# Gated stage: low part of the last 64 mixing tokens stacked under the high part, and one v tile for the last rows of two batches

## The diff under test

Two things are done in the gated stage. In `mix`, the contraction tile of the last 64 tokens holds their high part in one half of the partitions and their low part in the other, and the matching tile of the mixing matrix holds its 64 rows twice (GpSimd copies them, in the first round in which it splits weights); two matmuls replace three. In `vees`, an even batch's padded last tile also takes the last 64 tokens of the next batch, and the odd batch has no last tile of its own. ScalarE and VectorE fill those columns for even batches, and two clears of the padding on VectorE go. The row of zeros that is stored for the experts' stage comes from another tile.

```diff
@@ GpSimd, weights(n) @@
                 if n == 0:
+                    pool.wait_ge(high_done, ST)
+                    nc.gpsimd.tensor_copy(wsg_h[BOTTOM, FULL, :], wsg_h[TOP, FULL, :].bitcast(F32)).then_inc(consts, 1)
+                    pool.wait_ge(low_done, ST)
+                    nc.gpsimd.tensor_copy(wsg_l[BOTTOM, FULL, :], wsg_l[TOP, FULL, :].bitcast(F32)).then_inc(consts, 1)
+                    pool.wait_ge(consts, 5)
@@ helpers @@
+        def vee_groups(b):
+            return [1] * ST if b % 2 == 0 else [1] * (FULL - 1) + [2]
+        def vn_rows(b, m):
+            return OWN[b % 2] if m == FULL else slice(0, P)
@@ ScalarE @@
             def x_high(b):
-                for cols in halves:
+                for n, cols in enumerate(halves):
+                    if n == 1 and b % 2 == 0:
+                        nc.scalar.copy(x_h[:, :, S:SP], xT[:, (b + 1) * KT:(b + 2) * KT, TAIL])
                     nc.scalar.copy(x_h[:, :, cols], xT[:, b * KT:(b + 1) * KT, cols]).then_inc(xh_done, 1)
...
                         act.wait_ge(vn_done, ST * b + m + 1)
-                        nc.scalar.copy(vn_h[:, m, :], vn[:, m, :]).then_inc(vnh_done, 1)
+                        rows = vn_rows(b, m)
+                        nc.scalar.copy(vn_h[rows, m, :], vn[rows, m, :]).then_inc(vnh_done, 1)
@@ VectorE @@
-            nc.vector.memset(x_h[:, :, S:SP].bitcast(F32), 0.0).then_inc(pads, 1)
-            nc.vector.memset(x_l[:, :, S:SP].bitcast(F32), 0.0).then_inc(pads, 1)
...
+                    if n == 1 and b % 2 == 0:
+                        nc.vector.tensor_sub(x_l[:, :, S:SP], xT[:, (b + 1) * KT:(b + 2) * KT, TAIL],
+                                             x_h[:, :, S:SP].bitcast(F32))
...
                 def low(m):
                     dve.wait_ge(vnh_done, ST * b + m + 1)
-                    nc.vector.tensor_sub(vn_l[:, m, :], vn[:, m, :], vn_h[:, m, :].bitcast(F32)).then_inc(vnl_done, 1)
+                    rows = vn_rows(b, m)
+                    dst = vn_l[:, m, :] if m < FULL else vn_h[OWN[1 - b % 2], m, :]
+                    nc.vector.tensor_sub(dst, vn[rows, m, :], vn_h[rows, m, :].bitcast(F32)).then_inc(vnl_done, 1)
@@ TensorE @@
             def vees(b, step, first=False):
-                for m in range(ST):
+                for m, groups in enumerate(vee_groups(b)):
...
             def mix(b):
+                pe.wait_ge(consts, 5)
                 pe.wait_ge(vnh_done, ST * (b + 1))
                 pe.wait_ge(vnl_done, ST * (b + 1))
                 for n in range(2 * KT):
                     free(MIX + n, b)
                     m = n % KT
-                    split_product(sbank[:, (MIX + n) % 4, 0:HALF], [(vn_h, vn_l, wsg_h, wsg_l)] * ST,
-                                  slice(P * m, P * (m + 1)), halves[n // KT]).then_inc(mixed_mm, 1)
+                    dst, lhs, rhs = sbank[:, (MIX + n) % 4, 0:HALF], slice(P * m, P * (m + 1)), halves[n // KT]
+                    nc.tensor.matmul(dst, vn_h[:, FULL, lhs], wsg_h[:, FULL, rhs], start=True, stop=False)
+                    nc.tensor.matmul(dst, vn_h[:, FULL, lhs], wsg_l[:, FULL, rhs], start=False, stop=False)
+                    split_product(dst, [(vn_h, vn_l, wsg_h, wsg_l)] * FULL, lhs, rhs, begun=True).then_inc(mixed_mm, 1)
```

More of the change, by code:

```diff
@@ L149, in moe_block @@
         vn_h = mb("vn_h", [P, ST, FF], F32R)
-        vn_l = mb("vn_l", [P, ST, FF], F32R)
+        vn_l = mb("vn_l", [P, FULL, FF], F32R)
         g_h = mb("g_h", [P, KT, S], F32R)
@@ L1006, in _ @@
                 sp.dma_start(bsg[:, :], b_sg.rearrange("(a n) -> a n", a=1).broadcast_to([P, S])).then_inc(bsg_in, 16)
[L1008 to L1011, removed]
+            sp.wait_ge(pads, 1)
+            sp.dma_start(x2_dram[TOK:TOK + 1, :].rearrange("o (a n) -> (o a) n", n=P - LAST),
+                         logT[0:DM // (P - LAST), P + LAST:2 * P]).then_inc(zero_stored, 16)
             sp.wait_ge(vu_mm, VU * B)
@@ L1029, in x_high @@
             def x_high(b):
-                for cols in halves:
+                for n, cols in enumerate(halves):
+                    if n == 1 and b % 2 == 0:
+                        nc.scalar.copy(x_h[:, :, S:SP], xT[:, (b + 1) * KT:(b + 2) * KT, TAIL])
                     nc.scalar.copy(x_h[:, :, cols], xT[:, b * KT:(b + 1) * KT, cols]).then_inc(xh_done, 1)
             def gelus(b):
-                for m in range(ST):
+                for m, groups in enumerate(vee_groups(b)):
                     act.wait_ge(vu_mm, VU * b + m + 1)
-                    nc.scalar.activation(vn[:, m, :], sbank[:, (VEE + m) % 4, :], ACT.Gelu_apprx_tanh).then_inc(vu_out, 1)
+                    nc.scalar.activation(vn[:, m, :], sbank[:, (VEE + m) % 4, :],
+                                         ACT.Gelu_apprx_tanh).then_inc(vu_out, groups)
                 for n in range(2 * KT):
@@ L1077, in rows_out @@
                 nc.scalar.copy(x2[b][0:r, m, :], tbank[0:r, n % 2, :]).then_inc(x2_out, 1)
+            act.wait_ge(zero_stored, 16)
             for n in TURNS[0]:
@@ L1110, in norms @@
             def norms(b):
-                for m in range(ST):
+                for m, groups in enumerate(vee_groups(b)):
                     dve.wait_ge(vu_out, VU * b + m + 1)
-                    nc.vector.bn_stats(stats[:, m, :], vn[:, m, :]).then_inc(stats_done, 1)
+                    nc.vector.bn_stats(stats[:, m, :], vn[:, m, :]).then_inc(stats_done, groups)
                 for m in range(ST):
@@ L1124, in low @@
                     dve.wait_ge(vnh_done, ST * b + m + 1)
-                    nc.vector.tensor_sub(vn_l[:, m, :], vn[:, m, :], vn_h[:, m, :].bitcast(F32)).then_inc(vnl_done, 1)
+                    rows = vn_rows(b, m)
+                    dst = vn_l[:, m, :] if m < FULL else vn_h[OWN[1 - b % 2], m, :]
+                    nc.vector.tensor_sub(dst, vn[rows, m, :], vn_h[rows, m, :].bitcast(F32)).then_inc(vnl_done, 1)
                 for m in range(ST):
-                    nc.vector.tensor_scalar(vn[:, m, :], vn[:, m, :], mv[:, m, 0:1], rstd[:, m:m + 1],
+                    rows = vn_rows(b, m)
+                    nc.vector.tensor_scalar(vn[rows, m, :], vn[rows, m, :], mv[rows, m, 0:1], rstd[rows, m:m + 1],
                                             ALU.subtract, ALU.mult).then_inc(vn_done, 1)
@@ L1194, in _, with split_product @@
         def _(pe):
-            def split_product(dst, pairs, lhs_cols, rhs_cols):
+            def split_product(dst, pairs, lhs_cols, rhs_cols, begun=False):
                 n = 0
@@ L1200, in split_product @@
                         mm = nc.tensor.matmul(dst, a[:, i, lhs_cols], b[:, i, rhs_cols],
-                                              start=(n == 0), stop=(n == 3 * len(pairs) - 1))
+                                              start=(n == 0 and not begun), stop=(n == 3 * len(pairs) - 1))
                         n += 1
@@ L1216, in vees @@
                     split_product(sbank[:, (VEE + m) % 4, :], [(x_h, x_l, win_h, win_l)] * KT,
-                                  slice(P * m, P * (m + 1)), slice(FF, FF2)).then_inc(vu_mm, 1)
+                                  slice(P * m, P * (m + 1)), slice(FF, FF2)).then_inc(vu_mm, groups)
                 for n in range(2 * KT):
@@ L1265, in _ @@
             pe.wait_ge(weights_low, SHARES)
-            pe.wait_ge(pads, 4)
+            pe.wait_ge(pads, 2)
             vees(0, -1, first=True)
@@ L1310, in moe_block @@
         STEER_FILLS = [(c, e, v) for c, steps in enumerate(STEER_STEPS) for e, v in enumerate(steps) if v != 1.0]
-        OWN = 2 * B + len(STEER_FILLS)
+        OWN_FILLS = 2 * B + len(STEER_FILLS)
         @block.gpsimd
@@ L1379, in _ @@
             dve.wait_ge(route_const, CONSTS)
-            dve.wait_ge(route_own, OWN)
+            dve.wait_ge(route_own, OWN_FILLS)
             step(nc.vector.tensor_reduce(rmax[:, :], lg[:, :, 0:E], AX_X, ALU.max))
```

## The computation

```
def _moe_ref(x, w_in, g_ln, w_sg, b_sg, w_out):
    h = gelu_tanh(x @ w_in)                      # 512 -> 1024
    u, v = h[..., :512], h[..., 512:]
    v_n = (v - mean(v)) / sqrt(var(v) + 1e-6) * g_ln
    v_s = einsum('ts,bsd->btd', w_sg, v_n) + b_sg[None, :, None]   # mixes the 576 tokens
    return x + (u * v_s) @ w_out
```

## Where the time went without the edit

| | value |
|---|---|
| time, median of 3 runs | 795.11 us |
| the profiled execution: its own time, its span | 796.08 us, 794.3 us |
| mean granted TensorE clock over the span | 0.981 |
| TensorE matmul busy | 740.2 us, 93% of the span |
| VectorE, ScalarE, GpSimd busy | 460.2, 344.1, 199.3 us |
| stretch 218 to 465 us (gated stage): span, TensorE busy, VectorE busy, ScalarE busy | 247.00, 238.99, 116.40, 79.37 us |
| granted clock in that stretch | 0.99 |
| share of the chain that ended last: TensorE, VectorE, GpSimd | 88%, 4%, 0% |

### Its profile

How to read it: one execution, slowest core, us unless ns; L and a number is a source line. 1 busy time by engine, 2 the same in 40 slices (tenths; PEclk the granted TensorE clock), 3 DMA queues, 4 the chain that set the end, 5 groups by cost and what they waited for, 6 DMA issues and landing times.

```text
span 794.3 us, 15362 instructions
## 1 busy us (share of the span) xinstructions
PE 740.2 (93%) x5059; PEld 645.7 (81%) x5060; DVE 460.2 (58%) x1022; ACT 344.1 (43%) x747; POOL 199.3 (25%) x375
## 2 busy tenths in 40 slices
PE   4699999999989999999999987999999999999892
PEld 3598888888769989989989967788888888887772
DVE  7689889988535525526425466746545565463221
ACT  2477778777535115125034171543525435251110
POOL 4258888756220000000000002021121211212122
PEclk9999999999999999999999997999999999999997
DMA  7733333332000000000005067643526435201010
GB/s 163 223 79 79 73 85 89 70 78 66 17 16 1 1 1 1 1 1 2 1 1 212 2 239 252 224 144 145 198 103 232 160 141 199 97 22 53 18 53 12
DMA packets 80934, 70.57 MB, mean 89 GB/s; under 512 B 61352, under 2 KB 61352, under 8 KB 80842
## 3 DMA queue, kind: packets, MB, share of 16 engines
q1 hardware_dynamic: 76874, 58.52, 24.1%
q0 software_dynamic: 4000, 11.28, 4.3%
HBM read 59.72 MB, written 11.90 MB: 90 GB/s over the span
## 4 chain that ended last, share of the span: by engine, by line
PE 88%; DVE 4%; DMA 2%; issue 2%; SPq 2%; ACT 1%; POOL 0%; POOLq 0%; DVEq 0%; ACTq 0%
PE sbank L1200 28%; PE sbank L1780 11%; PE sbank L1782 10%; PE sbank L1781 10%; PE tbank L801 5%; PE sbank L830 3%; PE sbank L831 3%; PE obank L874 3%; PE obank L801 3%; PE obank L880 2%; PE tbank L1805 1%; PE tbank L1765 1%; PE obank L1805 1%; PE obank L885 1%; SPq L425 1%
## 5 line engine op out<-in xcount | busy, mean ns | idle before, releaser
L1578 POOL DMA_INDIRECT out_dram<-y,sid x25 | 25.3, 1010 | 217.5 <-DVE y L1741 214.8
L1780 PE MATMUL sbank<-w_high,xsT_h 128*128 x184 | 74.5, 405 | 1.9 <-DVE xsT_l L1705 1.7
L1567 POOL COPY gid<-slots 128x1 int32 (+1 forms) x25 | 7.3, 293 | 270.0 <-DVE slots L1474 262.0
L1296 DVE TENSOR_TENSOR w_low<-w_low,w_high (+1 forms) x64 | 74.0, 1221 | 0.4 <-ACT w_high L1647 0.3
L1782 PE MATMUL sbank<-w_low,xsT_h 128*128 x184 | 72.5, 394 | 0.0
L1781 PE MATMUL sbank<-w_high,xsT_l 128*128 x184 | 72.5, 394 | 0.0
L605 ACT ACTIVATE probs<-sbank,nmax 128x128 f32<-128x128 f32 (+3 forms) x128 | 67.4, 534 | 10.7 <-DVE nmax L708 10.2
L1780 PE MATMUL sbank<-w_high,hidT_h 128*128 x176 | 71.0, 403 | 0.2
L830 PE MATMUL sbank<-k,q 128*128 128x256 f32 (+1 forms) x192 | 69.8, 374 | 0.8 <-ACT probs L605 0.8
L1782 PE MATMUL sbank<-w_low,hidT_h 128*128 x176 | 68.9, 391 | 0.0
L1781 PE MATMUL sbank<-w_high,hidT_l 128*128 x176 | 68.5, 389 | 0.0
(11 more groups left out here) (260 smaller groups left out, 1924.4 us busy)
## 6 DMA issues: line engine op xcount, KB each, us to landing
w_low<-in_moe_w_dram SPq DMA_DIRECT2D x16, 2048.0 KB, 11.6
k_raw<-in_k_dram SPq DMA_DIRECT2D x32, 128.0 KB, 2.6
q_raw<-in_q_dram SPq DMA_DIRECT2D x32, 128.0 KB, 2.6
v_raw<-in_v_dram SPq DMA_DIRECT2D x32, 128.0 KB, 2.4
x_dram<-x SPq DMA_DIRECT2D x4, 1024.0 KB, 4.4
win_raw<-in_moe_w_in_dram SPq DMA_DIRECT2D x1, 2048.0 KB, 8.3
wsg_raw<-in_moe_w_sg_dram SPq DMA_DIRECT2D x1, 1152.0 KB, 6.3
wout_raw<-in_moe_w_out_dram SPq DMA_DIRECT2D x1, 1024.0 KB, 10.8
```

The source lines that it names most:

```text
L1296: nc.vector.tensor_sub(w, w.bitcast(F32), piece(w_high, high_place, i).bitcast(F32)).then_inc(wlow_done, 1)
L1780: nc.tensor.matmul(dst, xh, wh, start=first, stop=False)
```

## A guess before measuring

The prediction took TensorE as the limit in the changed stage, busy for 238.99 of 247 us. It summed 795.1 - 9.6 (matmuls that go) + 0.5 (GpSimd's copies) = 786.0 us, range 783.0 to 789.5.

## On the chip

Change in run time: -1.0%.

The changed kernel took 786.86 us (median of 4 runs, 786.02 to 788.7) beside 795.75 us for the kernel before (median of 4, 793.01 to 797.51). The ratio is 0.9895, with a 95% interval of 0.9866 to 0.9925: faster by 1.05% (0.75 to 1.34%), about 8.4 us (6.0 to 10.7). The profiled executions differ by 8.9 us of span, 794.3 to 785.4 us, at a granted clock of 0.981 and 0.979.

A forecast was written before the change was run, and what follows sets the result against it.

The forecast's parts named there:

- The rate of the matmuls: Gated stage: a removed matmul saves the spacing of matmuls, 134.6 ns for 288 columns, 222 ns for 512.
- 4.3 forecast for 32 matmuls: Mixing: one of 15 matmuls goes in each of 8 x 4 groups, 32 x 134.6 ns = 4.3 us saved.
- 5.3 forecast for 24: `vees` of batches 1 and 3: 12 matmuls of 512 columns go in each, 24 x 222 ns = 5.3 us saved.
- The other engines kept up: Mixing groups: VectorE idles 0.61 us for TensorE in each, and TensorE's group gets shorter by only 0.13 us.
- the wait ahead of each mixing stays: Ahead of each `mix`: the 0.66 us wait for the last low part stays, as 64 partitions take as long.
- 0.5 us of their 1.4 us: GpSimd's two copies, about 0.7 us each: up to 1.4 us can reach TensorE once; 0.5 us put down.
- The forecast of 9.1 us: Whole kernel: 9.6 us saved by removed matmuls, less 0.5 us for GpSimd's copies.
- The forecast's way to the other side: Shifted stages: half clock for some 20 us more gives 796 us; chances 0.07 within 0.5%, 0.02 slower.

## Review

### Why the prediction was right

The measured outcome is about 8.4 us less (6.0 to 10.7), 1.05%, and it comes from 56 matmuls that TensorE no longer does in a stage where it was busy for 238.99 of 247 us. This is shown, not only argued: with the 56 matmuls put back and all else of the change kept, the kernel took 797.02 us beside 795.32 us for the kernel before. Without them it takes 786.86 us.

**The rate of the matmuls held.** The prediction divided the length of a mixing by its 120 matmuls, 134.6 ns for 288 columns, and got 222 ns for the 512-column ones from what was left of a longer piece. In the traces of before and after the mixings lose 4.30 us (4.3 forecast for 32 matmuls) and `vees` of batches 1 and 3 lose 5.46 us (5.3 forecast for 24), 227 ns each. Had it taken the mean duration of one matmul from the table of lines, some 300 ns for 288 columns, it would have forecast more than twice as much for the mixing. Those durations overlap. The two kinds also come out one by one: the stacked low part alone made the kernel 3.4 us faster (2.2 to 4.6), the shared tile alone 4.1 us (3.0 to 5.3).

**A tile half filled with zeros costs TensorE as much as a full one, and that is what the change lives on.** The last contraction tile of the mixing had 64 rows of data and 64 of zeros; its matmuls are of the same size as the others, 128 by 128 with 288 columns, and start 0.13 us apart like them. With the low part in place of the zeros two matmuls do the work of three. Whether a matmul over 64 rows alone would have been cheaper isn't shown, as none stands in this stage. The Trainium skill, "TensorE: Matmul & The Clock Gate", section "LDWEIGHTS (loading the stationary operand)", says of the weight load that it goes by its columns and not by the rows of contraction; no run here tests it. By the formula of that section a load of 128 columns takes, as an estimate, 107 ns; the traces record 188 to 192 ns on average for those of this stage, and for the rate the traces decide.

**The other engines kept up.** The prediction read 0.61 us of idle time on VectorE in each mixing group and took 0.13 us of it away. After the change that idle time is 0.48 us, and each mixing is 1.08 us shorter, all that eight matmuls are worth. The timeline of VectorE after the change, in one group:

```profile
318.80 0.53 DVE L1167 SCALAR_TENSOR_TENSOR sbank<-sbank,gcol,bsg 128x288 f32<-128x288 f32 x1 [0.48 <-PE sbank L1221]
```

**The step that failed: that the wait ahead of each mixing stays.** The prediction argued that work on 64 partitions with as many columns takes as long. It does, 0.69 us for the last low part in both kernels, but the wait did not stay. TensorE waited 0.66 us ahead of `mix` in batches 1 to 3 before, and 0.94, 0.80 and 0.97 us after; with batch 0 the four waits grew by 0.87 us. Two parts can be told apart. Some 0.14 us come in every batch, also with the stacked low part alone. Another 0.14 to 0.17 us come in odd batches only, where the last rows lie in partitions 64 to 127. With the tile of v not shared, that part is gone (0.80 us in batch 1). It is nearly all ScalarE's last cast, which there begins 0.43 us behind the Gelu ahead of it in place of 0.31 us. The first part lies between the start of VectorE's last low part and TensorE's first matmul, 0.94 us or more in place of 0.79 us. Its cause isn't settled: it stayed with the stacked products last in each group (787.57 us), and with the low part written to its own half of the partitions (786.57 us).

**What the copies on GpSimd cost at the end isn't known to better than about 1 us.** The prediction let 0.5 us of their 1.4 us reach the end. With the copies alone the kernel took 795.77 us beside 795.32 us (ratio 1.0001, 0.9986 to 1.0017), which fits nothing as well as 0.5 us. In the trace TensorE lost 0.72 us to them in one round of the attention stage: that round took 12.16 us, and an undisturbed one takes 11.44 us. At the start of the gated stage the kernel with the copies was nevertheless only 0.26 us behind the kernel before, and the full change 0.28 us. For in the trace of the kernel before the four next rounds took 11.62 to 11.85 us each, and with the copies 11.44 or 11.47 us. GpSimd splits weights in all of these rounds, but also in three later ones and in an earlier one of 11.44 us, so this splitting alone isn't the cause. Whether the copies brought the shorter rounds, or other runs of the kernel before have them too, stays open.

The forecast of 9.1 us met 8.9 us between the two traces, and part of that is luck. The waits took back 0.87 us that the forecast didn't have. Against it stand 0.16 us more from the matmuls, 0.22 us less for the start of the gated stage, and 0.33 us behind that stage, which the change doesn't explain. The start of the gated stage lies between 221.72 and 223.67 us in the eight traces, so it can't be held to tenths of a microsecond in two of them. The range, 783.0 to 789.5 us, had to cover the spread between runs as well: those of the kernel before went from 793.01 to 797.51 us.

The forecast's way to the other side, a longer stretch at half clock, didn't come: the granted clock was 0.981 before and 0.979 after.

### What to carry to other kernels

Where one engine is busy nearly all of a stage and the chain of waits runs through it, count the instructions that go and multiply by the spacing of their starts, not by their durations. Look for padding in the contraction: two half-filled tiles, or the high and low part of one, can share a tile at the price of one. And before a delay of less than 1 us is called lost or caught up, compare more than one trace round by round: here single rounds differ by 0.2 to 0.9 us between traces, as much as the delay itself.

### What the runs showed of the hardware

**Work that moves to other partitions starts later on ScalarE and VectorE.** ScalarE's last cast in the norm follows a Gelu on all 128 partitions. ScalarE's timeline of the kernel after, in batch 1, where the cast works on partitions 64 to 127, and in batch 2, where it works on 0 to 63:

```profile
305.39 0.41 ACT L1054 ACTIVATE uT<-sbank 128x288 f32<-128x288 f32 x1 [0.68 <-PE sbank L1221]
305.82 0.61 ACT L1063 CAST vn_h<-vn 64x512 fp32r<-64x512 f32 x1
...
361.90 0.41 ACT L1054 ACTIVATE uT<-sbank 128x288 f32<-128x288 f32 x1 [0.68 <-PE sbank L1221]
362.21 0.61 ACT L1063 CAST vn_h<-vn 64x512 fp32r<-64x512 f32 x1
```

In batch 2 the cast begins 0.31 us behind the Gelu's start, with an overlap of 0.10 us; in batch 1 it is 0.43 us, with none. VectorE does the same with its norm of the last tile, batch 1 and then batch 2:

```profile
303.15 0.69 DVE L1145 TENSOR_TENSOR vn_l<-vn,vn_h 128x512 fp32r<-128x512 f32 x1 [0.45 <-ACT vn_h L1063]
303.87 0.55 DVE L1149 TENSOR_SCALAR vn<-vn,mv,rstd 64x512 f32<-64x512 f32 x1
...
359.66 0.69 DVE L1145 TENSOR_TENSOR vn_l<-vn,vn_h 128x512 fp32r<-128x512 f32 x1 [0.45 <-ACT vn_h L1063]
360.27 0.54 DVE L1149 TENSOR_SCALAR vn<-vn,mv,rstd 64x512 f32<-64x512 f32 x1
```

It begins 0.72 us behind the start of the operation ahead of it in batch 1, once that has ended, and 0.61 us in batch 2. The Trainium skill, "VectorE: DVE Perf Modes", section "Two Vector instructions with no wait between them", has this for VectorE: an instruction whose inputs or output start in another group of 32 partitions than the last one's is held until the earlier ones have finished. The trace agrees, with 0.11 us. ScalarE shows the same in this trace, with 0.12 us.

**The lower clock falls into different stretches from run to run.** The view by stretches, of the kernel before and then of the one with all matmuls put back, for the stretch up to the first mixing and for that mixing (the last columns are granted clock, DMA share and GB/s):

```profile
222.00:252.00 30.00, 28.22 (x157) 25.21 (x157) 11.14 (x23) 13.16 (x23) 2.03 (x8) 0.94 0.00 1
252.00:269.50 17.50, 17.50 (x121) 17.50 (x122) 11.71 (x22) 4.25 (x9) 0.00 (x0) 0.90 0.01 2
```

```profile
223.70:255.00 31.30, 29.42 (x156) 26.00 (x156) 11.53 (x24) 13.50 (x23) 2.31 (x8) 0.90 0.00 1
255.00:271.00 16.00, 15.96 (x120) 15.99 (x121) 11.62 (x22) 4.22 (x9) 0.00 (x0) 1.00 0.01 2
```

The same matmuls took 29.94 and then 17.53 us in the one, 31.37 and then 15.97 us in the other, as the time at the lower of the two clock levels (1.2 GHz) fell into the mixing or ahead of it. Had one read either stretch alone, it would have told of a loss of 1.43 us or of a gain of 1.56 us; but for the longer wait of 0.14 us in the first, neither has to do with the change. In the traces of before and after the two stretches have the same granted clock, 0.94 and 0.90, so the terms of the account can be compared.
